# Paired-bank evacuation in an expert MLP, with four of seven output sums carried by ScalarE

### What is the reference?

```python
def _moe_ref(x, w_in, w_out):                      # 1152 tokens, 512 -> 2048 -> 512
    h = np.maximum(x @ w_in, 0.0)
    return (h * h @ w_out).astype(np.float32)

def _moe2_ref(x, domain_probs, w1, w2):            # w1: [4, 512, 1024], w2: [4, 1024, 512]
    p = domain_probs / (domain_probs.sum(-1, keepdims=True) + 1e-09)
    out = np.zeros((N, D), dtype=np.float32)
    for e in range(E):
        h = np.maximum(x @ w1[e], 0.0)
        out += p[:, e:e + 1] * (h @ w2[e])
    return out
```

### Which lines change?

Three things are changed.

1. Per-unit instructions of the expert stage (288 elements) become one instruction over both banks (576 elements): the seeds, the two copies on ScalarE, the hidden blocks, the sums. The sums are written back to PSUM. TensorE waits for both units where it waited for one.
2. Of the seven parts, numbers 0, 1, 4 and 5 are no longer added by VectorE: ScalarE lays the sum so far into the pair of banks (`part_base`), TensorE accumulates upon it, and ScalarE copies the result to `acc` (`keep_part`). In the last step VectorE adds all seven. The order of the instructions around them is changed.
3. The probabilities lie in another order (token = 9 p + i on partition p), and the shares are stored by one DMA with runs of nine floats, where there were four DMAs of single floats.

```diff
-            for e in range(EXPERTS):
-                sp.dma_start(shares_row[e, :].rearrange("(i p) -> p i", p=P), p_norm[:, :, e],
-                             allow_slow_non_contiguous=True).then_inc(s_row, 16)
+            sp.dma_start(shares_row[:, :].rearrange("e (p i) -> p e i", p=P), p_norm[:, :, :]).then_inc(s_row, 16)
...
-            def first_seed(n, u):
+            def first_seed(n):
-                act.wait_ge(s_in, in_count(n, M1, u))
+                act.wait_ge(s_in, in_count(n, M1, 1))
...
-                nc.scalar.activation(ps[:, PAIR2 + u, 0:HT], ps[:, PAIR1 + u, 0:HT], ACT.Copy).then_inc(s_seed1, 1)
+                nc.scalar.activation(both(PAIR2), both(PAIR1), ACT.Copy).then_inc(s_seed1, 1)
...
+            def part_base(n, j):
+                k = OUT_ORDER[j]
+                act.wait_ge(s_kept, kept_count(n - 2, j))
+                if j == 0:
+                    act.wait_ge(s_kept, kept_count(n - 1, 4))
+                elif j == 1:
+                    act.wait_ge(s_h22, n + 2)
+                else:
+                    act.wait_ge(s_kept, kept_count(n, {4: 0, 5: 1}[j]))
+                nc.scalar.activation(both(part_bank(n, j)), acc[:, n % 2, k, :, :], ACT.Copy).then_inc(s_base, 1)
+
+            def keep_part(n, j):
+                k = OUT_ORDER[j]
+                act.wait_ge(s_part, part_count(n, j, 1))
...
+                nc.scalar.activation(acc[:, n % 2, k, :, :], both(part_bank(n, j)), ACT.Copy).then_inc(s_kept, 1)
...
+                if m > 1:
+                    part_base(m, 1)
                 for j in range(FORMS - 1):
                     form_high(n, j)
+                    if j in BY_SEED:
+                        keep_part(m, j)
+                    if m > 1 and j < 2:
+                        part_base(m, j + 4)
...
             def block_sum(n, q):
-                nc.vector.tensor_tensor(h_raw[:, q, u, :], ps[:, pair + u, 0:HT], h_raw[:, q, u, :], ALU.add)\
-                    .then_inc(s_total, 1)
+                nc.vector.tensor_tensor(both(pair), both(pair), h_raw[:, q, :, :], ALU.add).then_inc(s_total, 1)
...
-                add_part(m, 4, 0)
-                form_low(n, 3)
-                add_part(m, 4, 1)
-                add_part(m, 5, 0)
-                form_low(n, 4)
-                add_part(m, 5, 1)
-                add_part(m, 6, 0)
-                form_low(n, 5)
-                add_part(m, 6, 1)
+                add_part(m, 6)
...
                     elif k == M2:
-                        pe.wait_ge(s_seed1, 2 * n + u + 1)
+                        pe.wait_ge(s_seed1, n + 1)
...
-                                           fc_hi[:, k, kt, :], fc_lo[:, k, kt, :], kt == 0, kt == 1)
+                                           fc_hi[:, k, kt, :], fc_lo[:, k, kt, :], kt == 0 and not based, kt == 1)
...
-    laid_out["probs"] = probs.reshape(-1, 128, probs.shape[1]).swapaxes(0, 1)
+    laid_out["probs"] = probs.reshape(128, -1, probs.shape[1]).swapaxes(1, 2)
```

More of the change, by code:

```diff
@@ L35, in attention_then_mlps @@
     N, D = B * S, PAIRS * P
-    EXPERTS = probs.shape[2]
+    EXPERTS = probs.shape[1]
     SCALE = 1.0 / DH ** 0.5
@@ L190, in attention_then_mlps @@
         ident = little("ident", [P, P])
-        p_raw = little("p_raw", [P, TILES, EXPERTS])
+        p_raw = little("p_raw", [P, EXPERTS, TILES])
         p_sum = little("p_sum", [P, 3, TILES])
-        p_norm = little("p_norm", [P, TILES, EXPERTS])
+        p_norm = little("p_norm", [P, EXPERTS, TILES])
         warm = little("warm", [P, 1])
@@ L270, in attention_then_mlps @@
         s_acc = sem("s_acc")
+        s_base = sem("s_base")
+        s_kept = sem("s_kept")
         s_comb = sem("s_comb")
@@ L442, in part_count, with by_seed, acc_count, kept_count @@
             return 14 * n + 2 * j + u + 1
+        BY_SEED = [0, 1, 4, 5]
+        BY_SUM = [2, 3, 6]
+        def by_seed(n, j):
+            return n < STEPS - 1 and j in BY_SEED
+        def acc_count(n, j):
+            return len(BY_SUM) * n + (BY_SUM.index(j) if n < STEPS - 1 else j) + 1
+        def kept_count(n, j):
+            return len(BY_SEED) * n + BY_SEED.index(j) + 1
+        def base_count(n, j):
+            return len(BY_SEED) * (n - 2) + BY_SEED.index(j) + 1
+        def low_count(n, k):
+            j = OUT_ORDER.index(k)
+            return FORMS * n + (j if n == 0 else [0, 1, 2, 4, 5, 3, 6][j]) + 1
+        def both(pair):
+            return ps[:, pair:pair + 2, 0:HT]
         def part_bank(n, j):
@@ L912, in first_seed, with second_seed @@
                 elif n == 1:
-                    act.wait_ge(s_h21, u + 1)
+                    act.wait_ge(s_h21, 1)
                 else:
-                    act.wait_ge(s_acc, part_count(n - 2, 2, u))
-                nc.scalar.activation(ps[:, PAIR2 + u, 0:HT], ps[:, PAIR1 + u, 0:HT], ACT.Copy).then_inc(s_seed1, 1)
-            def second_seed(n, u):
-                act.wait_ge(s_in, in_count(n, M6, u))
+                    act.wait_ge(s_acc, acc_count(n - 2, 2))
+                nc.scalar.activation(both(PAIR2), both(PAIR1), ACT.Copy).then_inc(s_seed1, 1)
+            def second_seed(n):
+                act.wait_ge(s_in, in_count(n, M6, 1))
                 if n == 0:
@@ L923, in second_seed, with fifth_product, third_total @@
                 elif n == 1:
-                    act.wait_ge(s_c12, u + 1)
+                    act.wait_ge(s_h12, 1)
                 else:
[L926 to L931, removed]
+                    act.wait_ge(s_acc, acc_count(n - 2, 6))
+                nc.scalar.activation(both(PAIR3), both(PAIR2), ACT.Copy).then_inc(s_seed2, 1)
+            def fifth_product(n):
+                act.wait_ge(s_in, in_count(n, M5, 1))
                 if n > 0:
[L933 to L938, removed]
+                    act.wait_ge(s_fc_lo, low_count(n - 1, M7))
+                nc.scalar.activation(h_raw[:, C12, :, :], both(PAIR1), ACT.Copy).then_inc(s_m5, 1)
+            def third_total(n):
+                act.wait_ge(s_in, in_count(n, M7, 1))
                 if n > 0:
-                    act.wait_ge(s_fc_lo, FORMS * (n - 1) + OUT_ORDER.index(M6) + 1)
+                    act.wait_ge(s_fc_lo, low_count(n - 1, M6))
                     act.wait_ge(s_tc, 4 * (n - 1) + 4)
-                nc.scalar.activation(h_raw[:, C22, u, :], ps[:, PAIR2 + u, 0:HT], ACT.Copy).then_inc(s_u3, 1)
+                nc.scalar.activation(h_raw[:, C22, :, :], both(PAIR2), ACT.Copy).then_inc(s_u3, 1)
             def form_high(n, j):
@@ L947, in form_high @@
                 if k == M1:
-                    act.wait_ge(s_h11, 2 * n + 2)
+                    act.wait_ge(s_h11, n + 1)
                 elif k == M2:
-                    act.wait_ge(s_h21, 2 * n + 2)
+                    act.wait_ge(s_h21, n + 1)
                 elif k == M3:
@@ L971, in out_high @@
                 nc.scalar.activation(wc_hi[:, k, :, :], src, ACT.Copy).then_inc(s_wc_hi, 1)
+            def part_base(n, j):
[11 more added lines that the diff above has]
+                act.wait_ge(s_part, part_count(n, j, 1))
+                if n + j == 0:
+                    act.wait_ge(s_xf_lo, 4 * FORMS)
+                elif n > 1:
+                    act.wait_ge(s_base, base_count(n, j))
+                nc.scalar.activation(acc[:, n % 2, k, :, :], both(part_bank(n, j)), ACT.Copy).then_inc(s_kept, 1)
             def rows(n):
@@ L1094, in _ @@
             for n in range(STEPS):
-                first_seed(n, 0)
-                first_seed(n, 1)
+                first_seed(n)
                 if n == 0:
@@ L1106, in _ @@
                     form_high(n - 1, 6)
-                second_seed(n, 0)
-                second_seed(n, 1)
+                if n > 2:
+                    part_base(n - 1, 0)
+                second_seed(n)
                 if n == 1:
                     form_high(0, 4)
-                fifth_product(n, 0)
-                fifth_product(n, 1)
+                fifth_product(n)
                 if n == 1:
                     form_high(0, 5)
-                third_total(n, 0)
-                third_total(n, 1)
+                third_total(n)
                 if n == 0:
@@ L1124, in _ @@
                     form_high(0, 6)
-                g = (n + 1) // 2
+                m, g = n - 1, (n + 1) // 2
+                early = IN_ORDER[:4] if n % 2 and n < STEPS - 1 else []
+                for k in early:
+                    wa_high(MOE1_SUBS + g, k)
+                if m > 1:
+                    part_base(m, 1)
                 for j in range(FORMS - 1):
                     form_high(n, j)
-                    if n % 2 and n < STEPS - 1:
-                        wa_high(MOE1_SUBS + g, IN_ORDER[j])
+                    if j in BY_SEED:
+                        keep_part(m, j)
+                    if m > 1 and j < 2:
+                        part_base(m, j + 4)
+                    if early and j in (2, 3, 4):
+                        wa_high(MOE1_SUBS + g, IN_ORDER[j + 2])
```

(130 more changed lines are left out.)

65 lines of the change are left out of this document (24 added, 41 removed).

### What does the profiler show before the change?

One profiled execution on the slowest core, in us unless ns is written; L12 is line 12 of the kernel. 1 busy time (PEld: TensorE's weight loads), 2 busy tenths in 40 slices (PEclk: granted clock), 3 DMA queues, 4 the chain that ended last, 5 costly groups with the idle time before them and its releaser, 6 DMA issues.

```text
span 688.8 us, 13005 instructions
## 1 busy us (share of the span) xinstructions
PE 608.8 (88%) x4858; PEld 588.8 (85%) x4858; DVE 525.3 (76%) x948; ACT 298.0 (43%) x623; POOL 407.5 (59%) x286
## 2 busy tenths in 40 slices
PE   8899995089999999668999999889889989989977
PEld 6799994089999998668899889889889889988966
DVE  6884965036757787898977887897897897898795
ACT  2785633122433544424534543544443453453413
POOL 4798700283252389967667757856856766775300
PEclk9999999589999999999999999999999999999998
DMA  8833009521120110011021012101102101100004
GB/s 257 260 127 112 1 1 4 59 96 62 40 73 12 62 62 0 1 62 62 19 79 62 24 39 80 56 24 62 62 1 79 62 18 62 63 1 1 1 10 129
DMA packets 21646, 39.41 MB, mean 57 GB/s; under 512 B 6864, under 2 KB 7120, under 8 KB 21584
## 3 DMA queue, kind: packets, MB, share of 16 engines
q1 hardware_dynamic: 21504, 38.43, 21.0%
q10 hardware_dynamic: 80, 0.15, 0.1%
HBM read 36.19 MB, written 2.38 MB: 56 GB/s over the span
## 4 chain that ended last, share of the span: by engine, by line
PE 56%; DVE 29%; DMA 6%; issue 4%; ACT 2%; SPq 2%; POOL 1%; ACTq 0%; DVEq 0%
PE ps L1760 18%; PE ps L1762 17%; PE ps L1761 17%; DVE fc_lo L1398 10%; DVE h_raw L1392 9%; DVE acc L1415 6%; DMA raw_a<-in_wa 3%; DMA k_buf<-in_k 2%; ACT fc_hi L959 2%; DVE acc L1413 1%; PE ps L1748 1%; SPq L590 1%; PE ps L1903 1%; DVE t_form L1229 1%; DVE h_raw L1363 1%
## 5 line engine op out<-in xcount | busy, mean ns | idle before, releaser
L1760 PE MATMUL ps<-xf_hi,wa_hi 128*128 128x288 f32 x672 | 202.9, 302 | 26.7 <-DVE acc L1415 8.5
L1761 PE MATMUL ps<-xf_lo,wa_hi 128*128 128x288 f32 x672 | 198.8, 296 | 0.0
L1762 PE MATMUL ps<-xf_hi,wa_lo 128*128 128x288 f32 x672 | 198.2, 295 | 0.0
L1760 PEld LDWEIGHTS ps<-xf_hi,wa_hi 128*128 128x128 f32 x672 | 126.5, 188 | 34.4 <-DVE acc L1415 12.7
L959 ACT ACTIVATE fc_hi<-h_raw 128x576 fp32r<-128x576 f32 x112 | 75.8, 679 | 184.1 <-DVE h_raw L1392 116.5
L1760 PE MATMUL ps<-fc_hi,wc_hi 128*128 128x288 f32 x448 | 135.6, 303 | 11.2 <-DVE acc L1415 7.8
L1761 PE MATMUL ps<-fc_lo,wc_hi 128*128 128x288 f32 x448 | 132.7, 296 | 0.0
L1762 PE MATMUL ps<-fc_hi,wc_lo 128*128 128x288 f32 x448 | 132.1, 295 | 0.0
L1762 PEld LDWEIGHTS ps<-xf_hi,wa_lo 128*128 128x128 f32 x672 | 127.1, 189 | 0.0
L1761 PEld LDWEIGHTS ps<-xf_lo,wa_hi 128*128 128x128 f32 x672 | 126.8, 189 | 0.0
L1398 DVE TENSOR_TENSOR fc_lo<-h_raw,fc_hi 128x576 fp32r<-128x576 f32 x112 | 108.1, 966 | 16.4 <-ACT fc_hi L959 15.8
(11 more groups left out here) (112 smaller groups left out, 978.8 us busy)
## 6 DMA issues: line engine op xcount, KB each, us to landing
raw_a<-in_wa SPq DMA_DIRECT2D x48, 256.0 KB, 3.7
raw_c<-in_wc SPq DMA_DIRECT2D x16, 512.0 KB, 4.1
raw_b<-in_wb SPq DMA_DIRECT2D x8, 512.0 KB, 4.3
q_buf<-in_q SPq DMA_DIRECT2D x8, 288.0 KB, 4.2
share<-shares_row SPq DMA_DIRECT2D x8, 288.0 KB, 3.3
result<-rows_out SPq DMA_DIRECT2D x12, 192.0 KB, 2.3
k_buf<-in_k SPq DMA_DIRECT2D x15, 144.0 KB, 3.9
v_loc<-in_v_near SPq DMA_DIRECT2D x4, 512.0 KB, 4.2
```

The source lines that it names most:

```text
L1760: nc.tensor.matmul(dst, a_hi, b_hi, start=first, stop=False, skip_group_check=True)
L1761: nc.tensor.matmul(dst, a_hi, b_lo, start=False, stop=False, skip_group_check=True)
L1762: return nc.tensor.matmul(dst, a_lo, b_hi, start=False, stop=last, skip_group_check=True)
```

### How fast was the old version?

| | before |
|---|---|
| time, median of 3 | 691.26 us |
| profiled execution: its time, its span | 690.58 us, 688.8 us |
| busy: TensorE matmul, VectorE, ScalarE, GpSimd | 608.8, 525.3, 298.0, 407.5 us |
| TensorE, longest single wait (for `wb_lo`, L681) | 28.0 us |
| granted TensorE clock, 105 to 115 us, 125 to 140 us, 140 to 145 us, 145 to 150 us | 1.00, 0.50, 0.55, 1.00 |
| DMA, 115 to 125 us: GB/s | 32 |
| TensorE busy in a typical 22 us of the expert stage (572 to 594 us) | 20.27 us, 149 matmuls |
| median time from issue to landing: `raw_a` over the whole span | 3.7 us |
| DMA packets under 512 B | 6864 |
| the four stores of the shares, 4.5 KB each: from issue to landing | 21.1 us |

### Faster or slower?

Slower: a run takes 3.5% more time than it did.

The changed kernel takes 715.08 us (median of 4 runs, 710.81 to 719.41), against 691.32 before: a ratio of 1.035, with a 95% interval of 1.028 to 1.043. It is slower by 24 us, where 651 us were forecast.

The account below looks back on a forecast made before the run. TensorE was taken as the bound: nearly full after the shares, with 22.9 us of matmuls in each 24.9 us expert step. 691.3 less 27 (shares) and 13 (expert stage) gave 651 us, range 641 to 665.

Parts of the forecast that it names:

- The shares: At the share stores from 102.22 us: one store with nine floats a run brings TensorE back at about 114; 27 us gained.
- the usual 3.7 us: At the weights load behind the shares: its last piece usually takes 3.7 us, not 22.42; weights expected by about 108 us.
- the 1 to 2 us for it: At TensorE's restart after the shares: 1 to 2 us more gained because the clock need not climb back from 0.50.
- The expert stage: In the expert stage's steps of 24.9 us: net about 0.9 us gained a step, times 14 steps, 13 us.
- the whole 2.0 us of waits: Between a step's 168 matmuls: 2.0 us of TensorE waiting for banks that VectorE still adds from.
- 1.0 us for the paired seed: At M2: it must wait for the seed of both units, a new cost of about 1.0 us of TensorE per step.
- under half busy: On ScalarE in the expert stage: eight added copies of pairs, at most 6 us a step, on an engine under half busy.
- The other side: On ScalarE: in-order copies hold back high parts and seeds, 3 us in each of 14 steps, 693 us; slower: chance 0.02.

### Why was the prediction wrong?

**The main cause.** The kernel is slower because of the order of instructions that came with the moved adds, on two engines that each work strictly in order. On ScalarE, the copy of part 5, which frees the banks of the next step's first product (M1), stands behind the rounding of an operand that VectorE has not made yet: TensorE stood 2.9 us a step there, 40.9 us in 14 waits. On VectorE, three low forms (the low parts of operands of the output products) were moved to the head of the next step. They stand ahead of a hidden block that TensorE needs 4.8 us into the step, for its fourth product (M5). With this order the low forms took longer too, 1.36 us on average where it was 0.94. GpSimd, working at the same time, makes them slow: in a kernel that left out most of its low parts of the weights, the low forms at the head of a step took 0.76 to 0.84 us in the steps where little else was left to it, and 1.65 to 1.85 in the others. Mending the first order alone left the kernel at 715.6 us, the second alone at 719.3, and both together brought 665.7. With every add left on VectorE, the moved low forms alone took it from 668.2 to 706.8 us. With the second order mended alone, the granted clock fell to 0.83 or 0.84 in five of 13 steps and took back what the missing wait gave: 26.5 us for a step at nearly full clock, 28.6 on average.

**The shares: 27 us forecast, 23 measured; the mechanism was right.** The kernel before with the new store alone took 667.4 us, where it took 690.1 beside it. The forecast had the weights land at 108 us, by the usual 3.7 us; they landed at 111.1, 5.9 us after the last was issued. And the clock had to climb back all the same, so that the 1 to 2 us for it were not gained: it was 0.53 from 118 to 123 us and 1.00 from 123, where it was 0.55 from 140 to 145 before. The Trainium skill, page "DMA: Bandwidth & Descriptors", section "Specifications", puts the least transfer for line rate at 512 B. Both stores are under it. What changed is the number of pieces, 6864 packets under 512 B before and 2720 after, and the number of DMAs, four and one: each of the four stores took 21.1 us (median) from issue to landing, the one takes 3.1. No run separates the number of pieces from the number of DMAs.

**The expert stage: 13 us gained forecast, 41.8 us lost in 13 steps; this is the step that failed.** The forecast took the whole 2.0 us of waits off each step and added only 1.0 us for the paired seed; the copies on ScalarE were put at nothing, as it was "under half busy". But a mean load says nothing of when one instruction comes free: ScalarE was idle 2.08 us with the two copies queued behind it, and its copy of part 5 then ended last of all. Of the 2.0 us, too, not all were waits for VectorE's adds: from 313 us on, such waits of the kernel before were 18.2 us, and 6.4 us were for weights that ScalarE rounds. The measured step is 22.4 us of matmuls, 2.9 at M1, 1.0 at the second product (M2), 0.9 at M5, 0.2 of restarts, 0.2 for a longer wait at M1 in every other step and 0.5 of clock, 28.1 in all. The seed's pause had the size forecast, 1.0 us at M2, but it was not a price that adds up: with the seed made by unit again, a step at full clock stayed at 27.4 us, as the time was lost again at M5. Neither the low forms moved to the head of the step nor the clock was in the sum.

**The other side was named, with too small a chance and too small a sum.** It was that ScalarE's copies hold back what stands behind them, at 3 us a step: that the size was right is in part luck. The direction was in part the reverse, the copies being held back by the instruction ahead of them. Its time, 693 us, was put on top of a gain of 13 us that wasn't there. A chance of 0.02 for slower was not earned: the order of the two queues around the wait that ends a step had not been laid out in time.

**The moved adds were not the fault.** With both orders mended, the seed by unit and the last weights rounded behind the seed, the kernel took 648.3 us, 0.939 of the kernel before; the same kernel with all adds on VectorE took 660.2, or 0.953 on its own chip. The moved adds are thus worth about 10 us. The pairs by themselves did nothing (668.2 us with them, 667.4 without).

### What carries over to other kernels?

Before work is moved to an engine with idle time, write down its queue around the wait that sets the pace, with the time at which each instruction is released: work that frees a buffer belongs ahead of anything that waits for a third engine. Look for the same fault on the engine that was relieved, where instructions were moved to make room. When a mended order gains nothing, look where the wait went and what the clock did before dropping the theory. Here a second chain took over in one case and a lower clock in the other, and only both mended orders together showed their 49 us.

### What did the runs show of the hardware?

- VectorE's low forms and subtractions, with two inputs in SBUF, took 0.75 us for 576 columns, and up to 1.85 us while GpSimd worked; with GpSimd's work cut down in every other step they returned to 0.76 us there. Additions and blocks with one input in PSUM took 0.75 us throughout. The Trainium skill, page "SBUF — State Buffer", section "Who interferes with whom", says that a VectorE instruction with two SBUF inputs contends with a GpSimd instruction that reads SBUF, and one with at most one SBUF input, outside the two-port modes, does not; the traces agree.
- A pause of TensorE can cost more than its length, or nothing more. With one wait of about 3 us in each step and no other, the granted clock was 0.94 in 11 of 13 steps, which lasted 26.8 to 27.4 us, and 1.00 in two of 25.9. With a pause of 1.0 to 1.3 us at M2 as well, it fell to 0.83 or 0.84 in five of 13 steps, and these lasted 30.0 to 30.9 us where a step at 0.99 lasted 26.5. But where M5 waited for VectorE in any case, a step took 27.4 us at 0.94 as at 1.00. Which pattern of pauses brings the clock down stays open here.
